# Start-up of a fused attention and gated-MLP kernel: a new order of loads and of every engine's work on the first four units

## The edit

Five lists are rewritten for the work up to about unit 6; the computation is the same.

- SP: the loads of units 0 to 3 come first (q, k, v, v_win in the order of use), with a few w_in tiles between; unit 4's inputs and w_out tiles 0 to 2 follow. Before, w_out tile 0, w_in tiles, and inputs of unit 4 stood among them. Later, w_out tiles 5 to 15 stand ahead of q, k_win and v of unit 5.
- POOL, DVE and ACT: attention of units 0 to 3 comes before the work on weight tiles; DVE's first `low_out` moves from the start to after `split_x(3)`, and `split_g(0)` stands before `band_maxima(4)`.
- PE: `first_product(0, 0)` runs its four k tiles in one go after `outputs(3)`, then `band_scores(4)` and `pooled_scores(4)`, then `first_product(0, 1)`. There are fewer matmuls on zeros: 12 at the start for 18, and four `keep_busy` or `busy_for_turns` fewer between the units.
- Unit 2's outputs go to banks 0 and 1, where its scores were, and not to banks 4 and 5; so unit 2's outputs no longer wait for unit 1's split.

```diff
@@ -208,7 +208,7 @@
             return acc[:, 1:3] if n < AHEAD else att[:, 0:2]
 
         def out_bank(n):
-            return banks[:, 4:6] if n < AHEAD - 1 else acc[:, 1:3]
+            return (banks[:, 4:6], banks[:, 4:6], banks[:, 0:2], acc[:, 1:3])[n]
 
         def x_out(n):
             return out_bank(n)[:, :, 0:HALF] if n < AHEAD else ATT_OUT
@@ -361,50 +361,51 @@
                         sp.dma_start(out[TB * j + P * t:TB * j + P * (t + 1), :], staged(m)).then_inc(stored[m % 2], 16)
 
                 load_q(0)
-                load_v(0)
                 load_const()
                 load_k(0)
+                load_q(1)
+                load_k(1)
+                load_q(2)
+                load_v(0)
+                load_k(2)
+                load_q(3)
+                load_v_win(0)
+                load_k(3)
+                load_v(1)
+                load_v_win(1)
+                load_w_in(0)
+                load_v(2)
+                load_v_win(2)
+                load_w_in(1)
+                load_v(3)
+                load_v_win(3)
+                load_w_in(2)
+                load_w_in(3)
+                load_q(4)
+                load_k(4)
+                load_k_win(4)
+                load_w_in(4)
                 load_w_out(0)
-                load_q(2)
-                load_q(1)
-                load_v_win(0)
-                load_k(1)
-                load_w_in(0)
-                load_q(4)
-                load_v(1)
-                load_k(2)
-                load_w_in(2)
-                load_k(3)
-                load_w_in(1)
-                load_q(3)
+                load_masks()
+                load_w_in(5)
+                load_w_in(6)
+                load_v(4)
                 load_w_out(1)
-                load_v(3)
-                load_k_win(4)
-                load_v(2)
-                load_v(4)
-                load_v_win(1)
-                load_k(4)
-                load_v_win(2)
-                load_w_in(4)
-                load_masks()
+                load_w_in(7)
                 load_w_out(2)
-                load_w_in(3)
-                load_w_in(5)
-                load_v_win(3)
+                for f in range(8, FT):
...
@@ -490,36 +491,36 @@
                                             ALU.subtract).then_inc(w_in_split, 1)
 
                 pool_q(0)
+                pool_q(1)
+                normalize_band(0)
+                pool_q(2)
+                normalize_pooled(0)
                 pool_v(0)
-                pool_q(1)
-                pool_q(2)
-                normalize_band(0)
+                pool_q(3)
+                normalize_band(1)
+                normalize_pooled(1)
                 pool_v(1)
-                normalize_pooled(0)
-                normalize_band(1)
-                low_in(0)
-                normalize_pooled(1)
-                pool_q(3)
                 normalize_band(2)
                 normalize_pooled(2)
                 pool_v(2)
+                normalize_band(3)
+                normalize_pooled(3)
                 pool_v(3)
-                normalize_pooled(3)
-                normalize_band(3)
+                low_in(0)
                 pool_q(4)
...
@@ -554,6 +555,8 @@
                     if 2 <= n <= AHEAD:
                         pe.wait_ge(shifted, n - 1 + n // AHEAD)
                         pe.wait_ge(exp_pool, n - 1 + n // AHEAD)
+                        if n == AHEAD:
+                            pe.wait_ge(x_split, AHEAD - 1)
                     elif n > AHEAD:
                         pe.wait_ge(x_split, n - 1)
                         pe.wait_ge(prob_copied, 2 * n)
@@ -634,7 +637,7 @@
 
                     s = work(n)
                     pe.wait_ge(prob_copied, 2 * n + 2)
-                    if 1 <= n < AHEAD - 1:
+                    if n == 1:
                         pe.wait_ge(x_split, n)
                     pe.wait_ge(v_pooled, pair(n) + 1)
                     for tiles in one_batch(n):
@@ -735,7 +738,7 @@
                     if f < FT - 1:
                         last.then_inc(g_used, 1)
 
-                keep_busy(WARM_UP)
+                keep_busy(12)
                 band_scores(0)
                 pooled_scores(0)
                 keep_busy(BUSY)
@@ -743,35 +746,28 @@
                 band_scores(1)
                 pooled_scores(1)
                 keep_busy(BUSY)
-                keep_busy(BUSY)
                 turn_band(0)
                 band_scores(2)
                 pooled_scores(2)
-                keep_busy(BUSY)
                 turn_pooled(0)
                 keep_busy(BUSY)
-                turn_band(1)
-                outputs(0)
-                turn_pooled(1)
                 band_scores(3)
                 pooled_scores(3)
+                outputs(0)
+                turn_band(1)
+                turn_pooled(1)
                 turn_band(2)
                 turn_pooled(2)
                 busy_for_outputs(1)
                 outputs(1)
-                busy_for_turns(3)
-                busy_for_turns(3)
-                band_scores(4)
-                busy_for_turns(3)
+                turn_band(3)
                 turn_pooled(3)
                 outputs(2)
-                turn_band(3)
+                outputs(3)
+                first_product(0, 0)
+                band_scores(4)
                 pooled_scores(4)
-                outputs(3)
-                first_product(0, 0, range(KT - 1))
-                first_product(0, 1, range(KT - 1))
-                first_product(0, 0, range(KT - 1, KT))
-                first_product(0, 1, range(KT - 1, KT))
+                first_product(0, 1)
                 first_product(0, 2)
                 first_product(0, 3)
                 first_product(0, 4)
...
@@ -955,72 +951,72 @@
 
                 clear()
                 pool_k(0)
-                low_out(0)
+                band_maxima(0)
                 pooled_maxima(0)
-                band_maxima(0)
                 pool_k(1)
                 band_inverses(0)
                 band_maxima(1)
+                pooled_inverses(0)
                 pooled_maxima(1)
-                pooled_inverses(0)
                 pool_k(2)
+                band_maxima(2)
                 band_inverses(1)
-                band_maxima(2)
+                pooled_maxima(2)
+                pooled_inverses(1)
                 pool_k(3)
-                pooled_inverses(1)
-                pooled_maxima(2)
                 band_inverses(2)
+                band_maxima(3)
                 combine(0)
+                pooled_maxima(3)
                 pooled_inverses(2)
-                band_maxima(3)
                 split_x(0)
-                pooled_maxima(3)
                 band_inverses(3)
-                low_out(1)
+                pooled_inverses(3)
+                combine(1)
+                split_x(1)
+                combine(2)
                 pool_k(4)
-                combine(1)
-                pooled_inverses(3)
-                split_x(1)
-                low_out(2)
-                combine(2)
                 split_x(2)
-                pooled_maxima(4)
                 combine(3)
                 split_x(3)
+                split_g(0)
                 band_maxima(4)
-                split_g(0)
                 split_g(1)
+                pooled_maxima(4)
+                low_out(0)
                 split_g(2)
-                low_out(3)
...
@@ -1148,84 +1144,82 @@
 
                 act.preload_act_table_set(EXP_TABLES)
                 round_const()
-                round_out(0)
                 band_exp(0)
                 pooled_exp(0)
-                round_in(0)
                 band_exp(1)
+                copy_band(0)
                 pooled_exp(1)
                 copy_pooled(0)
-                copy_band(0)
                 band_exp(2)
                 pooled_exp(2)
                 upsample(0)
+                copy_band(1)
+                round_x(0)
                 copy_pooled(1)
-                round_x(0)
+                band_exp(3)
+                pooled_exp(3)
+                round_in(0)
+                copy_band(2)
+                copy_pooled(2)
+                upsample(1)
+                round_in(1)
+                round_x(1)
+                copy_band(3)
+                copy_pooled(3)
+                upsample(2)
+                round_x(2)
+                upsample(3)
+                round_x(3)
+                act.preload_act_table_set(MISH_TABLES)
+                round_in(2)
+                round_in(3)
+                round_out(0)
+                mish(0)
+                mish(1)
+                round_in(4)
                 round_out(1)
-                copy_band(1)
-                round_in(1)
-                band_exp(3)
-                copy_pooled(2)
-                copy_band(2)
-                round_in(2)
-                pooled_exp(3)
-                upsample(1)
-                act.preload_act_table_set(MISH_TABLES)
```

(147 more changed lines are left out.)

## The program it belongs to

```python
def _attn_ref(q, k, v):                       # 4 batches, 8 heads, 576 positions, 64 wide, float32
    q_d, k_d, v_d = (x.reshape(B, H, 144, 4, 64).mean(axis=3) for x in (q, k, v))
    out_up = np.repeat(softmax(scale * q_d @ k_d.T) @ v_d, 4, axis=2)
    mask = np.abs(pos[:, None] - pos[None, :]) < 4
    out_local = softmax(np.where(mask, scale * q @ k.T, -1e9)) @ v
    return out_up + out_local

x = attention output as (2304, 512)
h = x @ w_in                                  # w_in (512, 2048)
g = h * np.tanh(np.log1p(np.exp(h)))          # mish
out = g @ w_out                               # w_out (2048, 512)
```

## Where the time went without the edit

| | before |
|---|---|
| median time, us | 492.98 |
| span of the profiled execution, us | 491.7, beside the timed runs of 491.43 to 493.86 |
| PE busy | 478.7 us, 97% |
| PE weight loads busy | 429.9 us, 87% |
| DVE busy | 237.5 us, 48% |
| ACT busy | 201.6 us, 41% |
| POOL busy | 112.5 us, 23% |
| chain that ended last | PE 91%, DMA 3%, SP's queue 2%, DVE, issue, ACT, POOL 1% each |
| busiest PE groups | `first_product` matmuls 130.7 + 129.4 + 128.8 us, `second_product` matmuls 115.1 + 113.4 + 113.1 us |

### Its profile

One profiled execution on the slowest core, in us unless ns is written; L12 is line 12 of the kernel. 1 busy time (PEld: TensorE's weight loads), 2 busy tenths in 40 slices (PEclk: granted clock), 3 DMA queues, 4 the chain that ended last, 5 costly groups with the idle time before them and its releaser, 6 DMA issues.

```text
span 491.7 us, 10850 instructions
## 1 busy us (share of the span) xinstructions
PE 478.7 (97%) x4380; PEld 429.9 (87%) x4380; DVE 237.5 (48%) x495; ACT 201.6 (41%) x434; POOL 112.5 (23%) x188
## 2 busy tenths in 40 slices
PE   8688999999999999999999999999999999999997
PEld 7578898989989988999889889898998898999995
DVE  4847888454653644544635345435355253222220
ACT  3668476654633424525514444244355151211111
POOL 4788714323203303023022022022020110000000
PEclk9979999999999999999999999999999999999999
DMA  7994075133330230530300301101112000100001
GB/s 260 296 367 138 1 257 170 49 88 95 112 110 18 91 109 1 173 105 6 109 24 33 122 1 55 58 1 57 67 55 57 23 0 2 65 0 1 0 1 64
DMA packets 23729, 39.89 MB, mean 81 GB/s; under 512 B 2688, under 2 KB 12160, under 8 KB 23680
## 3 DMA queue, kind: packets, MB, share of 16 engines
q1 hardware_dynamic: 23680, 39.21, 25.1%
HBM read 34.48 MB, written 4.72 MB: 80 GB/s over the span
## 4 chain that ended last, share of the span: by engine, by line
PE 91%; DMA 3%; SPq 2%; DVE 1%; issue 1%; ACT 1%; POOL 1%; DVEq 0%; POOLq 0%
PE banks L731 40%; PE banks L716 39%; PE banks L666 2%; PE banks L647 2%; PE banks L586 2%; DMA v_win<-in_v_win 2%; PE banks L685 2%; PE banks L619 1%; PE banks L629 1%; PE banks L601 1%; SPq L334 1%; DMA w_out_raw<-in_w_out 1%; ACT w_in_high L1130 1%; POOL prob_pool L482 0%; POOL prob L474 0%
## 5 line engine op out<-in xcount | busy, mean ns | idle before, releaser
L716 PE MATMUL banks<-x_high,w_in_high 128*128 128x384 f32 x384 | 130.7, 340 | 1.8 <-DVE g_low L948 1.5
L946 DVE CAST g_high<-banks 128x384 fp32r<-128x384 f32 x96 | 53.3, 555 | 162.7 <-PE banks L731 121.3
L716 PE MATMUL banks<-x_high,w_in_low 128*128 128x384 f32 x384 | 129.4, 337 | 0.0
L716 PE MATMUL banks<-x_low,w_in_high 128*128 128x384 f32 x384 | 128.8, 335 | 0.0
L1139 ACT ACTIVATE banks<-banks 128x384 f32<-128x384 f32 x96 | 45.4, 476 | 194.2 <-PE banks L716 194.0
L731 PE MATMUL banks<-w_out_high,g_high 128*128 128x512 f32 x288 | 115.1, 400 | 0.0
L731 PE MATMUL banks<-w_out_high,g_low 128*128 128x512 f32 x288 | 113.4, 394 | 0.0
L731 PE MATMUL banks<-w_out_low,g_high 128*128 128x512 f32 x288 | 113.1, 393 | 0.0
L474 POOL TENSOR_TENSOR prob<-prob,small 128x432 f32<-128x432 f32 x24 | 22.7, 944 | 253.7 <-DVE small L907 253.7
L716 PEld LDWEIGHTS banks<-x_high,w_in_high 128*128 128x128 f32 x384 | 72.1, 188 | 5.9 <-DVE g_low L948 2.2
L716 PEld LDWEIGHTS banks<-x_low,w_in_high 128*128 128x128 f32 x384 | 72.1, 188 | 2.8
(11 more groups left out here) (72 smaller groups left out, 489.3 us busy)
## 6 DMA issues: line engine op xcount, KB each, us to landing
v_win<-in_v_win SPq DMA_DIRECT2D x24, 256.0 KB, 3.3
v_in<-in_v SPq DMA_DIRECT2D x32, 168.0 KB, 4.3
k_t<-in_k SPq DMA_DIRECT2D x16, 290.0 KB, 3.7
q_t<-in_q SPq DMA_DIRECT2D x24, 192.0 KB, 3.9
out<-stage SPq DMA_DIRECT2D x17, 256.0 KB, 2.1
k_win<-in_k_win SPq DMA_DIRECT2D x20, 216.0 KB, 4.0
w_out_raw<-in_w_out SPq DMA_DIRECT2D x16, 256.0 KB, 5.0
w_in_raw<-in_w_in SPq DMA_DIRECT2D x16, 256.0 KB, 10.0
```

The lines of the kernel that those rows point to most:

```text
L716: last = nc.tensor.matmul(hidden[:, g % HB, 0:TB], w, x[:, k, cols], start=(k == 0 and i == 0), stop=(k == KT - 1 and i == 2))
L946: nc.vector.tensor_copy(g_high[:, g % GB], x).then_inc(g_rounded, 1)
```

## Forecast, written ahead of the run

TensorE was taken to bound the kernel from the first MLP product on: some 5 us earlier start plus a 1.47 us wait gone, less about 1 and one or two us, net about 4.5 us: 488.4 us, range 485.4 to 492.2.

## Measured

Change in run time: +1.2%.

The changed kernel takes 499.05 us (median of five runs, 496.17 to 500.84) against 492.98 us before (five runs, 491.43 to 493.86). The ratio is 1.0115 with a 95% interval of 1.0085 to 1.0145: it is slower by 1.2%, outside the forecast range and on the other side. The profiled execution spans 499.0 us against 491.7 us.

A forecast was written before the change was run, and what follows sets the result against it.

The forecast's parts named there:

- TensorE bounds the kernel from the first MLP product on: Between 34 and 130 us TensorE waits long only once, 1.5 us for g; the stream's start and later losses count.
- loads would stop binding the first four units: Units 0 to 3: inputs loaded first, some 5.1 MB, arrive in about 19 us; loads then no longer bind.
- x of units 0 to 3 is whole at 29 to 30 us: Before the MLP stream: VectorE's work ends at 24 us without gaps, 5 us allowed; stream starts some 5 us earlier.
- VectorE's 18.6 us of work and 5 us of gaps: Start-up: 22.0 us of work less some 1 us clearing and 2.4 us w_out tiles, from 5.6 us, plus gaps.
- less filler and a lower clock at the stream's start: At the MLP stream's start: a loss of one or two us, shared with a possible wait for the third g.
- the 1.47 us wait for the first g: In the MLP stream: this wait goes, as g is split ahead of unit 4's maxima; part of 6.5 us gained.
- Unit 4's scores inside the stream: Unit 4's scores now run inside TensorE's MLP stream, a loss of about 1 us.
- the sum: Whole kernel: 6.5 us gained, against about 1 us for scores and one or two us more; net about 4.5 us.
- a wait for the third g behind a row of weight roundings: Early MLP stream: a possible loss, within the one or two us shared with less filler and a lower clock.
- The way to a slower time: Half clock at stream start, 3 us, and mish behind ScalarE's weight roundings, 5 us: 496 us; slower by over 0.5%: 0.09.
- the forecast 4.5 us: Whole kernel: the predicted net gain, giving 488.4 us; chance of faster by over 0.5%: 0.70.

## Review

### Why the prediction was wrong

The main cause of the measured outcome: VectorE's subtraction for the low part of a w_out tile (`w_out_low`) stood still for 8.48 us (0.68 us when alone) while GpSimd ran six subtractions for w_in (`w_in_low`) in a row, and the changed order put the split of g of tile 5 behind it. TensorE idled 5.91 us for that g and ran the next 24 matmuls in 6.94 us in place of some 4.2 us, at a granted clock of 0.60. With nothing but GpSimd's six operations moved to where VectorE has no such tile to do, the changed kernel took 489.95 us, against 491.60 us for the kernel before on the same chip (ratio 0.9959, 0.41% faster); as changed it was 1.15% slower.

Point by point:

- That TensorE bounds the kernel from the first MLP product on, and that the start of that stream and its later waits make the time: right. The lead at each piece of its work goes from +3.5 us to -7.0 us by 78 us of the kernel before, and the end differs by -7.3 us.
- That loads would stop binding the first four units: right. The wait for v_win (2.46 us) is gone, TensorE waits for no load in the first 37 us, and DMA has left the chain of waits.
- That x of units 0 to 3 is whole at 29 to 30 us, from VectorE's 18.6 us of work and 5 us of gaps, and that the stream of MLP matmuls starts then: the start came out so at full clock only, and there in part by luck. The stream started at 31.66 us in the changed kernel's profiled execution, in which the granted clock was 0.57 from 16 to 36 us. In the kernel with g split earlier, whose lists up to there are the same, the clock stayed at 1.00 and it started at 29.49 us. VectorE's work was sized right (18.8 us there), its gaps were not: 6.9 us, so that x of unit 3 was whole at 31.31 us only. The stream had not waited for it, as its first nine matmuls need x of units 0 to 2; the first matmul of the stream and VectorE's last operation for x of unit 3, in that kernel:

```profile
29.49 0.44 PE L719 MATMUL banks<-x_high,w_in_high 128*128 128x384 f32 x1 [1.03 <-DVE x_low L931]
```

```profile
30.75 0.56 DVE L931 TENSOR_TENSOR x_low<-banks,x_high 128x384 fp32r<-128x384 f32 x1 [0.55 <-ACT x_high L1121]
```

- That less filler and a lower clock at the stream's start cost one or two us: too little for the profiled execution. Between those two executions the start differs by 2.2 us, and the first 12 matmuls took 4.02 us at half clock (1.2 GHz) in place of 2.7 us, about 1.3 us more: 3.5 us together.
- That the 1.47 us wait for the first g goes: right. Between 37 and 61 us the changed kernel waits 0.55 us for the third g and 0.41 us for a w_out tile. Unit 4's scores inside the stream took 0.8 us, near the 1 us that was allowed.
- The step that failed is the sum where it took the stream to lose nothing later on but one or two us, with "a wait for the third g behind a row of weight roundings" as the only g at risk. The third g cost 0.55 us; the sixth cost 5.91 us and 2.7 us of clock behind it. The durations used for VectorE came from a list in which its work lay elsewhere beside GpSimd's; that such an operation's time depends on what GpSimd does at that moment was not asked, though the kernel before held the sign of it, one w_out_low of 6.54 us at 52.93 us beside six w_in_low. It cost nothing there, since g of tile 5 was still split 1.9 us ahead of need.
- The way to a slower time was named as a half clock at the stream's start and a late g, 496 us in all. The half clock came, and a late g came; but that g was not late for the reason given, weight roundings ahead of mish on ScalarE: the mish of tile 5 was done at 58.2 us, 8 us before VectorE took it up. That the two sizes lie close is luck.

How the loss divides: splitting g earlier alone took the kernel to 494.04 us, because the standstill (4.19 us then) only moved behind that split and TensorE still waited 1.97 us for a later g. Moving GpSimd's operations behind unit 5's normalization but ahead of unit 6's pooling gave 496.49 us: none of the six w_out_low right ahead of that split took over 1.09 us, but TensorE waited 3.82 us for that pooling.

With both waits gone, the gain is smaller than the forecast 4.5 us (1.65 us between the medians). The profiled execution of that kernel shows where part of it goes. It starts the stream at 30.55 us, 4.6 us ahead of the kernel before, and ends 2.1 us ahead. Its start-up runs in part at half clock: the granted clock is 0.74 from 16 to 36 us, and its first 12 matmuls take 3.72 us where the same 12 took 2.7 us at full clock; unit 4's scores in the stream take 0.8 us; waits for the third g and a w_out tile take 0.5 and 0.4 us. Against that stand the 1.47 us that are no longer waited for the first g. How much the start-up's clock costs in the other runs isn't shown.

What stays open is what makes the granted clock fall in the start-up. It was 0.57, 0.74, 0.83 and 1.00 from 16 to 36 us in four kernels with the same lists up to there, one profiled execution of each, and five more matmuls on zeros in one gap gave 0.91 and 493.51 us, no clear difference from the 494.04 us without them. The change itself took filler away, 6 matmuls at the start and five `keep_busy` or `busy_for_turns` between the units; no run put all of that back.

### What to carry to other kernels

Before moving elementwise work on VectorE, look at what GpSimd runs in the same microseconds: an operation with two SBUF inputs can stand for as long as GpSimd's whole run, so work that another engine is about to need must not lie behind it in VectorE's list. Look for the longest instance of a group, not its mean: 6.54 us beside 0.64 us in the kernel before was the warning, and its slack of 1.9 us was what the change used up. When an experiment's time says "no change", read its waits: here it had taken one wait away and made another.

### What the runs showed of the hardware

A waiting w_out_low on VectorE didn't get its turn between GpSimd's back-to-back w_in_low. Its length goes with what is left of GpSimd's run when it begins: 8.48 us beside a whole run of six (57.68 to 65.11 us), 6.54 us in the kernel before and 4.19 us in the kernel with g split earlier, where it began inside such a run, and 3.10 us beside a run of two. Each of the four ended 0.5 us after GpSimd's run, less than the 0.68 us that it takes alone. Beside GpSimd's shorter operations for q_pool and v_pool the slowing was small: 0.69 to 1.09 us (53.72 to 57.25 us in the changed kernel). GpSimd's operations were longer too where w_out_low ran beside them: in the kernel before, prob's normalization took 0.91 us at 16.07 us and 1.33 us at 69.49 us, beside w_out_low tiles.

The mean granted clock differs from execution to execution of one kernel: the changed kernel's runs spread over 4.7 us (496.17 to 500.84), and the mean clock of their spans from 0.976 (the longest) to 0.993 (497.23 us).
